# First tile of a grouped seven-tap convolution with two dense layers: another order of loads, taps, warm-up products and weight parts

**Profile.** The page is one execution under the profiler, slowest core; times in us unless marked ns, Lnnn a source line. Parts: engine busy times, 40 slices in busy tenths (PEclk is TensorE's granted clock), DMA queues, the critical chain, the costliest instruction groups (busy, mean ns, idle before and its releaser), DMA issues.

```text
span 1182.8 us, 27618 instructions
## 1 busy us (share of the span) xinstructions
PE 1168.9 (99%) x10162; PEld 1081.9 (91%) x10162; DVE 855.3 (72%) x1199; ACT 751.6 (64%) x1299; POOL 726.9 (61%) x555
## 2 busy tenths in 40 slices
PE   7999999999999999999999999999999999999998
PEld 6877888899998998889899998999999999899997
DVE  6778586886868769587795868868687795876443
ACT  4876665657566576666656666565665756666564
POOL 7787666565655656556565655656556565565554
PEclk9999999999999999999999999999999999999999
DMA  7321001000010101000010000100001010000000
GB/s 195 104 67 35 1 18 35 18 33 0 17 33 17 33 0 41 10 17 33 11 40 0 17 33 17 33 0 17 33 17 33 0 47 3 13 0 14 2 1 28
DMA packets 15783, 31.62 MB, mean 27 GB/s; under 512 B 1550, under 2 KB 9868, under 8 KB 15752
## 3 DMA queue, kind: packets, MB, share of 16 engines
q1 hardware_dynamic: 15564, 30.90, 8.1%
q10 hardware_dynamic: 188, 0.29, 0.1%
HBM read 24.89 MB, written 6.29 MB: 26 GB/s over the span
## 4 chain that ended last, share of the span: by engine, by line
PE 93%; POOL 3%; DVE 2%; ACT 1%; DMA 0%; issue 0%; SPq 0%; DVEq 0%; ACTq 0%
PE h L376 30%; PE acc L428 20%; PE h L396 13%; PE acc L409 13%; PE acc L438 9%; PE acc L418 6%; POOL g_lo L1176 2%; PE acc L477 1%; PE acc L481 0%; POOL in_lo L1170 0%; ACT g_hi L712 0%; DMA x_tile<-in_x 0%; DVE g_full L1011 0%; DVE h L971 0%; POOL out_lo L1170 0%
## 5 line engine op out<-in xcount | busy, mean ns | idle before, releaser
L1176 POOL TENSOR_TENSOR g_lo<-g_full,g_hi 128x512 fp32r<-128x512 f32 x511 | 685.5, 1342 | 442.2 <-ACT g_hi L712 441.8
L712 ACT ACTIVATE g_hi<-g_full 128x512 fp32r<-128x512 f32 x512 | 322.7, 630 | 108.1 <-PE acc L438 100.3
L1015 DVE SCALAR_TENSOR_TENSOR g_full<-pre,h 128x512 f32<-128x512 f32 x256 | 174.2, 681 | 137.1 <-ACT pre L699 137.0
L1002 DVE TENSOR_SCALAR pre<-h 128x512 f32<-128x512 f32 x240 | 165.8, 691 | 143.0 <-PE h L396 141.8
L696 ACT ACTIVATE pre<-pre 128x512 f32<-128x512 f32 x240 | 151.9, 633 | 168.8 <-DVE pre L1002 166.8
L699 ACT ACTIVATE pre<-h 128x512 f32<-128x512 f32 x256 | 153.5, 600 | 128.9 <-PE h L396 125.8
L376 PE MATMUL h<-feed_hi,in_lo 64*128 64x512 f32 x512 | 204.3, 399 | 1.8 <-DVE g_full L1011 1.4
L396 PE MATMUL h<-feed_hi,in_lo 64*128 64x512 f32 x512 | 203.9, 398 | 0.0
L409 PE MATMUL acc<-g_lo,out_tail 64*128 64x512 f32 x508 | 200.2, 394 | 2.2 <-POOL g_lo L1176 2.2
L396 PE MATMUL h<-feed_tail,in_tail_hi 64*128 64x512 f32 x512 | 201.7, 394 | 0.0
L418 PE MATMUL acc<-g_lo,out_tail 64*128 64x512 f32 x508 | 201.5, 397 | 0.0
(11 more groups left out here) (132 smaller groups left out, 3294.1 us busy)
## 6 DMA issues: line engine op xcount, KB each, us to landing
x_tile<-in_x SPq DMA_DIRECT2D x14, 960.0 KB
result<-o_tile SPq DMA_DIRECT2D x16, 384.0 KB, 2.3
stage_out<-in_moe_w_out SPq DMA_DIRECT2D x8, 384.0 KB, 4.2
stage_in<-in_moe_w_in SPq DMA_DIRECT2D x8, 256.0 KB, 2.8
gen<-in_weight_gen SPq DMA_DIRECT2D x16, 112.0 KB, 2.3
stage_tail<-in_moe_w_in SPq DMA_DIRECT2D x16, 64.0 KB, 2.9
stage_tail<-in_moe_w_in SPq DMA_DIRECT2D x8, 128.0 KB, 3.5
x_tile<-in_x SPq DMA_DIRECT2D x1, 768.0 KB
```

Source lines behind the costliest of these rows:

```text
L712: nc.scalar.activation(g_hi[:, f % RING, :], g_full[:, f % RING, :], ACT.Copy).then_inc(hi_ready, 1)
L1002: nc.vector.tensor_scalar(pre[:, f % RING, :], h_bank[f % RING][:, :], 0.0, None, ALU.min).then_inc(min_ready, 1)
L1015: nc.vector.scalar_tensor_tensor(out=g_full[:, slot, :], in0=pre[:, slot, :], scalar=1.0, in1=h_bank[slot][:, :], op0=ALU.min, op1=ALU.mul ...
L1176: nc.gpsimd.tensor_tensor(g_lo[:, slot, :], g_full[:, slot, :], g_hi[:, slot, :].bitcast(F32), ALU.subtract).then_inc(lo_ready, 1)
```

**Starting point.**

| what | before |
|---|---|
| time, median of 3 | 1183.36 us (1183.21 to 1183.54) |
| the profiled execution: time, span | 1184.32 us, 1182.8 us |
| PE busy | 1168.9 us (99%) |
| DVE, ACT, POOL busy | 855.3, 751.6, 726.9 us |
| PE busy in 0 to 10, 10 to 20 us | 6.23, 8.36 us |
| granted clock in 25 to 30, 30 to 35 us | 0.86, 0.80 |

**Task.**

```python
# x: 2 x 4096 x 192; weight_gen: 2 x 4096 x 8 heads x 7 taps; w_in: 192 x 2048; w_out: 2048 x 192 (two pairs)
w = exp(weight_gen - max(weight_gen, -1)); w = w / (sum(w, -1) + 1e-9)
x_pad = concatenate([zeros((B, 6, D)), x], 1)
out = einsum('bshk,bskhg->bshg', w, x_pad[:, arange(S)[:, None] + arange(7)].reshape(B, S, 7, 8, 24))
x = out.reshape(8192, 192)
h = x @ w_in1;  x = where(h > 0, h, exp(minimum(h, 0)) - 1) @ w_out1
h = x @ w_in2;  x = (h * clip(h + 3, 0, 6) / 6) @ w_out2
```

**Modification.** The first tile's seven rows per partition (the four own ones and the three before them) come in one run for partitions with a neighbour, in four loads, with two small ones for the first partition of each sequence; the three farthest rows are split between the queues of SyncE and ScalarE. All products of the first tile's sum, the own tap too, now wait for all of those loads. POOL's second tap is 4 instead of 2, VectorE has 2 instead of 4. TensorE's warm-up is 26 pairs of 512-column products of zeros in `g_hi`, cleared by VectorE, from the end of the first softmax on, and three more pairs between the turns of the first tile and the first phase; before it was 18 pairs on the identity from its completion on, and 5 pairs of 512 columns on the first weights. ScalarE makes one exponential of a zero ahead of its loads. Twenty parts of weights move by one to two steps, the third chunk's from steps 0 to 3 to steps 2 to 5. The declarations of semaphores are left out below.

```diff
@@ -39,12 +39,12 @@
 ATT_GEN = 2
 ATT_X = 17
 SIXTH = 1.0 / 6.0
-WARM_COLD = 18
-WARM_WIDE = 5
-
-
-FIRST_TAPS = [6, 4, 3, 1]
-FIRST_POOL_TAPS = [5, 2, 0]
+WARM_PAIRS = 26
+WARM_AGAIN = 3
+
+
+FIRST_TAPS = [6, 3, 2, 1]
+FIRST_POOL_TAPS = [5, 4, 0]
 TAP_ORDER = [(0, False), (1, False), (2, False), (1, True), (3, False), (2, True), (4, False), (3, True),
              (5, False), (4, True), (6, False), (5, True), (6, True), (6, True)]
 
@@ -214,8 +214,8 @@
 
 
 
-        cut_step = dict(zip(range(8, 8 * chunks), (0, 1, 2, 3, 4, 5, 6, 7, 9, 11, 13, 15, 16, 17, 18, 19,
-                                                   20, 21, 22, 23, 34, 36, 38, 40)))
+        cut_step = dict(zip(range(8, 8 * chunks), (2, 3, 4, 5, 6, 7, 8, 9, 11, 13, 15, 16, 17, 18, 19, 20,
+                                                   21, 22, 23, 24, 34, 36, 38, 40)))
 
         def cuts_at(step):
             return [n for n, at in cut_step.items() if at == step]
@@ -266,6 +266,11 @@
 
 
         halo_parts = [(s + first, s + last) for s in starts for first, last in ((1, 49), (49, per_batch))]
+
+        def rows_before(first, last, back):
+
+            at = x.rearrange("b s d -> (b s) d")[first * rows - back:last * rows - back, :]
+            return at.rearrange("(p r) d -> p r d", r=rows)
 
         def x_loads(t):
             if isinstance(t, int) and t == 0:
@@ -303,30 +308,36 @@
                 sp.dma_start(gen[:, :], gen_rows[:, bass.ds(t * tile_rows, tile_rows), :].rearrange("p r k -> p (r k)")
                              ).then_inc(gen_loaded, 16)
 
-            def load_x_first(t):
+            def load_x_first():
+
+                near = halo // 2
+                for first, last in halo_parts:
+                    sp.dma_start(x_tile[first:last, near:, :], rows_before(first, last, halo - near)[:, 0:tile_rows + halo - near, :]
+                                 ).then_inc(x_own, 16)
+                for s in starts:
+                    sp.dma_start(x_tile[s:s + 1, halo:, :], x_rows[s:s + 1, 0:tile_rows, :]).then_inc(x_own, 16)
+                for first, last in halo_parts[1::2]:
+                    sp.dma_start(x_tile[first:last, 0:near, :], rows_before(first, last, halo)[:, 0:near, :]
+                                 ).then_inc(x_loaded, 16)
+
+            def load_x_second(t):
 
                 ahead = max(0, halo - t * tile_rows)
-                if t:
-                    sp.wait_ge(tap_pool, 4)
-                    sp.wait_ge(att, (t - 1) * ATT_OPS + ATT_X)
+                sp.wait_ge(tap_pool, 4)
+                sp.wait_ge(att, (t - 1) * ATT_OPS + ATT_X)
                 sp.dma_start(x_tile[:, ahead:, :], x_rows[:, t * tile_rows + ahead - halo:(t + 1) * tile_rows, :]
-                             ).then_inc(x_loaded if t else x_own, 16)
-                if not t:
-                    for first, last in halo_parts:
-                        sp.dma_start(x_tile[first:last, halo // 2:halo, :], x_rows[first - 1:last - 1, rows - halo // 2:rows, :]
-                                     ).then_inc(x_near, 16)
-                    return
+                             ).then_inc(x_loaded, 16)
                 for s in starts:
                     sp.dma_start(x_tile[s + 1:s + per_batch, 0:ahead, :],
                                  x_rows[s:s + per_batch - 1, rows - ahead:rows, :]).then_inc(x_loaded, 16)
 
             load_gen(0)
-            load_x_first(0)
+            load_x_first()
             load_chunk(0)
             load_chunk(1)
             load_gen(1)
             load_chunk(2)
-            load_x_first(1)
+            load_x_second(1)
             load_chunk(3)
             load_chunk(4)
             load_gen(2)
@@ -604,22 +615,15 @@
                 return {8: (lambda: z_ready_to_turn(t), lambda: turn_begin(z_block, 1),
                             lambda: turn_half_done(n), lambda: turn_end(z_block, 1, z_turned))}.get
 
-            def warm(half, bank, n, weight, moving):
-                return nc.tensor.matmul(bank[:, 0:n], weight[half], moving[half], start=True, stop=True)
-
-            def warm_wide(pairs):
+            def warm(pairs):
+
                 for _ in range(pairs):
-                    warm(lower, acc_main[1], cols, in_hi[:, 0, 0:P], in_hi[:, 0, 0:cols])
-                    warm(upper, acc_tail[1], cols, in_hi[:, 0, 0:P], in_hi[:, 0, 0:cols])
-
-
-
-            pe.wait_ge(id_ready, 1)
-            for _ in range(WARM_COLD):
-                warm(lower, acc_main[1], tail, identity[:, :], identity[:, 0:tail])
-                warm(upper, acc_tail[1], tail, identity[:, :], identity[:, 0:tail])
-            pe.wait_ge(stage_hi, 1)
-            warm_wide(WARM_WIDE)
+                    for half, bank in ((lower, acc_main[1]), (upper, acc_tail[1])):
+                        nc.tensor.matmul(bank[:, :], g_hi[half, 0, 0:P], g_hi[half, 0, :], start=True, stop=True)
+
+            pe.wait_ge(zeros_ready, 1)
+            pe.wait_ge(att, 6)
+            warm(WARM_PAIRS)
             pe.wait_ge(att, ATT_OPS - 1)
             for j in range(tile_rows):
                 turn = nc.tensor.transpose(turned_first[:, j * P:(j + 1) * P], x_block(j), identity[:, :])
@@ -628,6 +632,7 @@
             for j in range(2):
                 turn = nc.tensor.transpose(turned_tail_first[:, j * P:(j + 1) * P], x_block(tile_rows + j), identity[:, :])
             turn.then_inc(x_turned, 2)
+            warm(WARM_AGAIN)
             phase(0, 0, 0, 1, 1, None, x_turns(1, 0), 0)
             pe.wait_ge(stage_lo, 4 * chunks)
             phase(steps // 2, 0, 1, 0, 0, (0, 1, 0, 1))
@@ -789,8 +794,10 @@
 
 
 
-            for first, last in halo_parts:
-                nc.scalar.dma_start(x_tile[first:last, 0:halo // 2, :], x_rows[first - 1:last - 1, rows - halo:rows - halo // 2, :]
+            act.wait_ge(zeros_ready, 1)
+            nc.scalar.activation(o_tile[:, 0, 0:1], g_hi[:, 0, 0:1].bitcast(F32), ACT.Exp)
+            for first, last in halo_parts[0::2]:
+                nc.scalar.dma_start(x_tile[first:last, 0:halo // 2, :], rows_before(first, last, halo)[:, 0:halo // 2, :]
                                     ).then_inc(x_loaded, 16)
             soften(0)
             move_soft(0, soft_first)
@@ -972,17 +979,17 @@
 
                 dve.wait_ge(att, 6)
                 dve.wait_ge(x_cleared, len(starts))
-                dve.wait_ge(x_own, 16)
+                dve.wait_ge(x_own, 16 * (len(halo_parts) + len(starts)))
                 multiply(total, own, soft[:, :])
                 dve.wait_ge(soft_moved, 1)
-                dve.wait_ge(x_near, 16 * len(halo_parts))
                 multiply(product[0], others[0], soft_first)
-                multiply(product[1], others[1], soft_first)
                 dve.wait_ge(att, 8)
                 add(product[0])
                 dve.wait_ge(x_loaded, x_loads(0))
+                multiply(product[1], others[1], soft_first)
+                dve.wait_ge(att, 9)
+                multiply(product[0], others[2], soft_first)
                 dve.wait_ge(att, 10)
-                multiply(product[0], others[2], soft_first)
                 add(product[1])
                 dve.wait_ge(att, 12)
                 add(product[0])
@@ -1085,6 +1092,7 @@
                 return (11 + f,) if f < 9 else ()
 
 
+            nc.vector.memset(g_hi[:, 0, :].bitcast(F32), 0.0).then_inc(zeros_ready, 1)
             convolve(0, range(6))
             first_sum()
             for part in range(3):
@@ -1187,17 +1195,16 @@
                                     base=0, pattern=[[-1, P]], channel_multiplier=1).then_inc(id_ready, 1)
 
             pool.wait_ge(att, 6)
-            pool.wait_ge(x_own, 16)
-            pool.wait_ge(x_near, 16 * len(halo_parts))
+            pool.wait_ge(x_own, 16 * (len(halo_parts) + len(starts)))
             def multiply_first(i):
                 nc.gpsimd.tensor_tensor(pool_taps[i].rearrange("p (n g) -> p n g", g=group),
                                         *tap_shares(FIRST_POOL_TAPS[i], soft[:, :]), ALU.mult).then_inc(tap_pool, 1)
 
             multiply_first(0)
-            pool.wait_ge(x_loaded, x_loads(0))
             multiply_first(1)
             pool.wait_ge(tap_pool, 2)
             nc.gpsimd.tensor_tensor(pool_taps[0], pool_taps[0], pool_taps[1], ALU.add).then_inc(tap_pool, 1)
+            pool.wait_ge(x_loaded, x_loads(0))
             multiply_first(2)
             for n in range(8):
                 cut_weight(n)
```

More of the change, by code:

```diff
@@ L163, in build_program @@
         x_own = sem("x_own")
-        x_near = sem("x_near")
         x_loaded = sem("x_loaded")
@@ L171, in build_program @@
         stage_lo = sem("stage_lo")
+        zeros_ready = sem("zeros_ready")
         id_zero = sem("id_zero")
```

**Predicted.** TensorE was taken to set the pace from 60 us on, its work unchanged, so gains lay only in the first 60 us or so. The terms -1.8 + 0.3 - 0.6 = -2.1 us gave 1181.2 us, range 1178.2 to 1184.6.

**Outcome.** The kernel needs nearly the same time, 0.23% more.

| | before | after |
|---|---|---|
| median | 1183.4 us (22 runs, 1181.43 to 1184.84) | 1185.88 us (22 runs, 1183.93 to 1190.52) |
| ratio, 95% interval | 1 | 1.0023 [1.0017, 1.0029] |
| profiled execution: time, span | 1184.32 us, 1182.8 us | 1185.97 us, 1184.2 us |
| first product of the first tile starts | 6.32 us (own tap), 7.67 us (the others) | 9.69 us (all) |
| first tile is turned on TensorE | 15.25 us | 18.06 us |

The account below looks back on a forecast made before the run.

Parts of the forecast that it names:

- The longer runs land earlier; 0.3 us lost: First tile's load: the own tap waiting with the others adds 0.97 us, less what longer runs land earlier; 0.3 us lost.
- Zeros raise the clock ahead of the turn; −1.8 us: TensorE before the first tile's turn: zeros raise the clock, so ten slow first-phase places save 10 x (0.42 - 0.24) = 1.8 us.
- the third chunk's term: Between the first activations: moving the third chunk's parts takes 1.24 us out of the chain; 0.6 us counted at the end.
- The rival that was named: TensorE's warm-up: zeros do not raise the clock, 26 pairs delay the turn 2.3 us; about 1185.3 us; chance of slower 0.13.

**Why the prediction was wrong.**

**The main cause.** The changed kernel took 1185.88 us against 1183.4, where 1181.2 was forecast, and the seven-row loads of the first tile, with the one wait for all of them, are why. With the old loads and their waits put back and all else changed it took 1183.59 us (1.0004 [0.9994, 1.0013] of the kernel before); with the new loads and waits alone in the old kernel it took 1185.56 us beside 1183.67 (1.0017 [1.0007, 1.0026]). The rows landed later and every product waited for them, the own tap too: the first product began at 9.69 us instead of 6.32, the first tile was turned at 18.06 us instead of 15.25, and the second tile's sum, which TensorE waits for, was ready at 49.13 us instead of 46.25. Near 1,012 us the profiled execution still ran 2.09 us late.

**The sum along the way.** Turn: +2.81 us (18.06 − 15.25), of which 2.02 are the landing (9.69 − 7.67) and the rest mostly the own product, 0.97 us, that now follows it. From the turn to the first product in the records: 2.92 us instead of 1.89, so +1.03; the three extra pairs lie there, at the low clock. From that product to the second tile's sum: 28.15 us instead of 29.11, so −0.96. Together +2.88 us. Not all of it reaches the end: the two profiled spans differ by 1.4 us, the medians of the times by 2.48, and the profiled execution of the kernel before was 0.9 us slower than its median. Where the loop gives part of the delay back is not known. About 0.25 us of the difference in the medians lies outside the span: the time exceeds it by 1.78 us in the changed kernel and by 1.53 to 1.56 in the kernel before.

**"The longer runs land earlier; 0.3 us lost": the step that failed.** The prediction took it that a longer run arrives sooner and pays for most of the 0.97 us of the own product that moves behind the wait. The opposite came. In the four profiles with seven-row runs the first product started at 8.51, 8.70, 8.83 and 9.69 us; in the three with separate loads over all partitions the neighbours' product started at 7.39, 7.67 and 8.09. From 3 to 8 us the DMA engines moved 191 to 201 GB/s with the long runs and 252 to 261 with the separate loads. The page "DMA: Bandwidth & Descriptors" of the Trainium skill (Specifications) asks only for at least 512 bytes for line rate. By that rule runs of 5,376 and of 3,072 bytes would do alike; within the same groups of partitions the traces come near it, with 12.3 and 14.1 bytes per ns in the mean packet, while the 3,072-byte packets of one load over all 128 partitions moved 18.3.

What in the new loads makes the rows late stays open. With the runs cut into four and three rows in the same groups, and the wait for all of them kept, the first product started at 7.93 us and the time was 1183.85 us (1.0004 [0.9995, 1.0014]). So the one wait for all rows is not by itself what costs most of the time. But the cut form also issued the first weights at 6.47 us instead of 4.43, so the length of the runs, the groups of 48 and 15 partitions and the weights queued close behind are not told apart.

**"Zeros raise the clock ahead of the turn; −1.8 us": the mechanism was half right, the gain zero.** The pairs of zeros did raise it: 26 pairs in 8.35 us is 0.32 us each on average, against 0.43 us at the low level, and they ended at 14.1 us, as forecast (14.3). The prediction did not follow what comes next. TensorE then waited 3.96 us for the late first tile, and the clock was granted at 0.50 from 20 to 25 us. The page "TensorE: Matmul & The Clock Gate" of the Trainium skill (Part 1) says of the low clock that "activity releases the throttle"; the trace agrees, with 1.00 granted from 10 to 15 us behind the first pairs, and shows the clock low again behind the wait. With the old loads the gap was 1.76 us, and the clock still averaged 0.66 from 15 to 25 us.

Even a clock held up was worth nothing that could be measured at the end. With the old loads and 33 pairs the first phase began at 17.3 us with 1.00 granted throughout, and the time was 1184.22 us beside 1183.67 (1.0005 [0.9995, 1.0015]). TensorE then stood 2.87 us for VectorE, which stood 2.44 us for the second tile's rows. Their transfer was issued at 22.2 us, behind the third weight chunk's five transfers, and these wait until POOL has cut the low parts of the first chunk, at 17.8 us (18.0 before). VectorE began the second tile's products at 29.51 us, against 29.36 before the change, when it had not waited for the rows; the second tile's sum was ready at 46.1 us, as before. The term's size, 10 x 0.18 us, was fair for TensorE alone: VectorE's first activations of the phase began at 21.60 us instead of 23.25, 1.65 us sooner. It was counted on a path that another transfer bounds. The prediction had named the gate, TensorE's wait for the second tile's sum, but let only the third chunk's term suffer from it.

**"Moving the third chunk's parts takes 0.6 us off": not isolated.** From the first product to the second tile's sum the kernel with the new loads and the old parts and taps took 28.79 us, the one with the new loads, the new parts and taps and the old warm-up 28.14: 0.65 us, close to the forecast, but these two differ in the taps as well. No run tried the parts alone.

**The rival that was named** (zeros do not raise the clock; 26 pairs hold up the turn until 17.5 us; 1185.3 us) comes close to the measured time, but by luck: the pairs did raise the clock and were over 4 us before the turn. How much the new warm-up adds to the loss stays open: with the old warm-up and all else changed the kernel took 1184.73 us (1.0014 [1.0004, 1.0023]), and this interval touches that of the full change.

**To carry to other kernels.**

When a wait is merged, ask when the first part of the data had been usable and what ran on it; fewer and longer transfers are no gain by themselves, and their landing is to be read from the trace. A warm-up that ends ahead of the work can lose what it gained, as with the gaps of 3.96 and 1.76 us here, so its length has to follow the landing of the data. And before counting a faster first phase, follow each of its partners, here VectorE and the second tile's transfer, to the next wait: the gain ends there.

**What was not expected of the hardware.**

With the DMA engines at about 100% busy from 3 to 8 us in both kernels, runs of 5,376 bytes in groups of 48 and 15 partitions moved 191 GB/s, where one load of 3,072-byte runs over all 128 partitions followed by shorter runs moved 259; which difference between the two forms does it is not settled. What was queued behind was slower too: the first chunk's `stage_in` landed 5.3 us after its issue instead of 4.4. Products of zeros, for their part, brought the granted clock up: 42 pairs of them ended with 1.00 granted from 15 to 20 us, and the 26 pairs averaged 0.32 us against 0.43 at the low level.
